# Scores of ten chunks from rounded parts of q and k, stacked on 120 rows of the array

### What does this kernel compute?

```python
for t in range(S):                                   # attention, per batch and head
    m_new = np.maximum(f_gate[:, :, t] + m, i_gate[:, :, t])
    f_stab = np.exp(f_gate[:, :, t] + m - m_new)
    i_stab = np.exp(i_gate[:, :, t] - m_new)
    m = m_new
    C = f_stab * C + i_stab * np.einsum('bhd,bhe->bhde', vt, kt)
    n = f_stab * n + i_stab * kt
    h_tilde = np.einsum('bhde,bhe->bhd', C, qt)
    denom = np.maximum(np.abs((n * qt).sum(-1)), 1.0)
    y[:, :, t] = sigmoid(o_gate[:, :, t]) * h_tilde / denom
# x is y with its heads side by side: (4, 768, 320)
h = x.transpose(0, 2, 1) @ U @ V                     # U 768x32, V 32x768
u = x + h.transpose(0, 2, 1)
out = u + np.maximum(u @ w_ch1, 0.0) @ w_ch2         # 320 -> 1280 -> 320
```

### What does the change do?

For ten chunks (4 and 5 of batch 1, 2 to 5 of batches 2 and 3) `scores` no longer reads the fp32 tile. Four transfers bring q and k raw onto 120 partitions (`load_parts`): rows 0 to 39, 40 to 79 and 80 to 119 hold three copies of the head dimension, split at the partition boundaries that the engines use. ScalarE rounds all 120 rows to fp32r (`high_qk`, two instructions), and VectorE overwrites 40 rows of k and 40 rows of q with the low parts (`low_qk`, four instructions). One fp32r matmul for each head over 120 rows then gives low k by high q, high k by high q and high k by low q. The raw and rounded tiles lie in memory that other things use at other times: the rounded one over chunks 2 to 4 of `x_parts`, so that the `split_x` steps of those chunks move to the end of the batch. The fp32 tile still gets q for `fade`.

```diff
--- before.py
+++ after.py
@@ -52,6 +52,16 @@
 HELD = range(1, TB)
 WARM = 4
 
+
+
+IN_PARTS = 2
+WITH_PARTS = [(b, c) for b in range(1, B) for c in range(4 if b == 1 else IN_PARTS, NC)]
+
+
+
+LOW_K, LOW_Q = (0, D), (P // 2, P // 2 + D)
+ROWS = ((LOW_K, (0, D)), ((D, P // 2), (0, P // 2 - D)), (LOW_Q, (0, D)), ((LOW_Q[1], 3 * D), (P // 2 - D, D)))
+
 GAP = ("gap",)
 
 
@@ -59,6 +69,18 @@
     if c < NC:
         return b, c
     return (b + 1, c - NC) if b + 1 < B else None
+
+
+def in_parts(b, c):
+    return (b, c) in WITH_PARTS
+
+
+def split_qk(b, c):
+
+    if not in_parts(b, c):
+        return [], [], []
+    low = [("qk_lo", b, c, i) for i in range(4)]
+    return [("qk_hi", b, c)], low[0:2], low[2:4]
 
 
 def on(kind, at, *more):
@@ -147,6 +169,7 @@
             steps += [("lift", b, c)]
     later = at_chunk(b, c + PRING)
     exps = [on("decay", later, part) for part in range(QUARTERS)]
+    hi, lo_k, lo_q = split_qk(b, c + IN_PARTS)
     if c == NC - 1:
         return steps + exps[0] + exps[1] + exps[2] + exps[3]
     if (b, c) == (1, 0):
@@ -156,9 +179,13 @@
         steps += exps[0] + exps[1] + exps[2] + [GAP] + exps[3]
         return steps + [("fade", b, c + 2), ("mask", b, GRING), ("split_u", 0)]
     steps += [GAP, ("unturn", b, c), ("combine", b, c)] + exps[0] + exps[1]
-    steps += [GAP, ("weigh", b, c + 1, 0), ("weigh", b, c + 1, 1)] + exps[2] + exps[3] + [GAP, ("finish", b, c), GAP]
-    steps += [("fade", b, c + 2)] if c + 2 < NC else []
-    return steps + [GAP] + ([("split_x", b, i) for i in ((0, 1) if (b, c) == (1, 1) else (c,))])
+    steps += [GAP, ("weigh", b, c + 1, 0), ("weigh", b, c + 1, 1)] + exps[2] + exps[3]
+    if c == NC - 2:
+
+
+        return steps + [("split_x", b, 2), GAP, ("finish", b, c), ("split_x", b, 3), GAP, GAP, ("split_x", b, c)]
+    steps += [GAP, ("finish", b, c), GAP, ("fade", b, c + 2), *hi, GAP, *lo_k, GAP, *lo_q]
+    return steps + [("split_x", b, i) for i in {(1, 1): (0, 1)}.get((b, c), (c,) if c < IN_PARTS else ())]
 
 
 
@@ -319,9 +346,16 @@
         warm = h_hi[:, 0, 0:P]
 
 
-        x_parts = sb("x_parts", [P, NC - 1, 2, DM], F32R)
-        spread = x_parts[:, :, :, :].rearrange("p c i n -> p (c i n)")[:, 0:S]
-        future = sb("future", [P, P], F32R)
+        x_cols = (NC - 1) * 2 * DM
+        x_flat = sb("x_flat", [P, x_cols + P], F32R)
+        x_parts = x_flat[:, 0:x_cols].rearrange("p (c i n) -> p c i n", c=NC - 1, i=2)
+        spread = x_flat[:, 0:S]
+        future = x_flat[:, x_cols:x_cols + P]
+
+
+
+        qk_raw = scratch[:, 2 * DM:2 * DM + 4 * PAIRS * P].rearrange("p (a i g t) -> p a i g t", a=2, i=2, t=P)
+        qk_parts = x_flat[:, x_cols + P - 4 * PAIRS * P:x_cols + P].rearrange("p (a i g t) -> p a i g t", a=2, i=2, t=P)
         future_raw = x_sb[:, 1, 0:P]
         ones_at = sb("ones_at", [P, P], F32R)
         out_sb = scratch[:, 0:2 * DM].rearrange("p (i n) -> p i n", n=DM)
@@ -385,6 +419,9 @@
         g_in = [sem(f"g_in{i}") for i in range(GRING)]
         g_masked = sem("g_masked")
         scored = sem("scored")
+        qk_raw_in = sem("qk_raw_in")
+        qk_hi_made = sem("qk_hi_made")
+        qk_split = sem("qk_split")
         decay_exp = sem("decay_exp")
         weighed = sem("weighed")
         valued = sem("valued")
@@ -427,6 +464,10 @@
         def qk_arrived(eng, b, c):
             eng.wait_ge(qk_in[c % RING], b * (32 * NC // RING) + 32 * (c // RING + 1))
 
+        def parts_before(b, c):
+
+            return WITH_PARTS.index((b, c))
+
         def kv_arrived(eng, b, c):
             eng.wait_ge(kv_in[c % RING], b * (16 * NC // RING) + 16 * (c // RING + 1))
 
@@ -475,9 +516,16 @@
                 sp.dma_start(gate_parts[:, :, 0, at], gates[:, :, at]).then_inc(gates_in[n], 16)
 
             def load_qk(b, c):
+                n = 1 if in_parts(b, c) else 2
                 for half in range(2):
-                    sp.dma_start(qk[lanes(half), c % RING].rearrange("p i g t -> p (i g t)"), qk_heads[b * NC + c, half]
-                                 ).then_inc(qk_in[c % RING], 16)
+                    sp.dma_start(qk[lanes(half), c % RING, 0:n].rearrange("p i g t -> p (i g t)"),
+                                 qk_heads[b * NC + c, half, :, 0:n * PAIRS * P]).then_inc(qk_in[c % RING], 16)
+
+            def load_parts(b, c):
+
+                for (r0, r1), (c0, c1) in ROWS:
+                    sp.dma_start(qk_raw[r0:r1].rearrange("p a i g t -> p a (i g t)"),
+                                 qk_heads[b * NC + c, :, c0:c1].rearrange("a d x -> d a x")).then_inc(qk_raw_in, 16)
 
             def load_kv(b, c):
                 sp.dma_start(kv[:, c % RING], kv_rows[b * NC + c]).then_inc(kv_in[c % RING], 16)
@@ -622,6 +670,16 @@
                     reload(b, a[0])
                     if b == 0:
                         load_rest(a[0])
+                elif kind == "split_lo" and a[0] == WPIECES - 1:
+                    sp.wait_ge(w_split, WPIECES)
+                    load_parts(*WITH_PARTS[0])
+                elif kind == "qk_lo" and a[1] == 3:
+
+
+                    n = parts_before(b, a[0]) + 1
+                    if n < len(WITH_PARTS):
+                        sp.wait_ge(qk_split, 4 * n)
+                        load_parts(*WITH_PARTS[n])
                 elif kind == "finish":
                     reload_o(b, a[0])
                 elif kind == "down" and a[2] == 1:
@@ -761,6 +819,14 @@
                 else:
                     act.wait_ge(w_down_in[i - UP_PIECES], 16)
                 act.activation(hi, raw, ACT.Copy).then_inc(w_hi_made, 1)
+
+            def high_qk(b, c):
+                act.wait_ge(qk_raw_in, 64 * (parts_before(b, c) + 1))
+
+
+                act.wait_ge(scored, b * NC + c)
+                for half in range(2):
+                    act.activation(qk_parts[0:3 * D, half], qk_raw[0:3 * D, half], ACT.Copy).then_inc(qk_hi_made, 1)
 
             act.wait_ge(table_cleared, 1)
             act.activation(table[:, 0:1], table[:, 1:2], ACT.Exp)
@@ -811,9 +877,13 @@
                     high(use, h_hi[:, a[1]], bank(use, BT), ACT.Relu)
                 elif kind == "split_hi":
                     split_high(*a)
+                elif kind == "qk_hi":
+                    high_qk(b, *a)
                 elif kind == "split_x":
                     c = a[0]
                     act.wait_ge(x_made, b * NC + c + 1)
+                    if c >= IN_PARTS:
+                        act.wait_ge(scored, b * NC + NC)
                     act.activation(x_parts[:, c, 0], x_sb[:, c], ACT.Copy).then_inc(x_hi_made, 1)
 
         @blk_.tensor
@@ -865,13 +935,21 @@
                           stop=True).then_inc(cols_turned, 1)
 
             def scores(b, c):
-                qk_arrived(pe, b, c)
+                if in_parts(b, c):
+                    pe.wait_ge(qk_split, 4 * parts_before(b, c) + 4)
+                else:
+                    qk_arrived(pe, b, c)
                 if (b, c) != (0, 0):
 
 
                     pe.wait_ge(weighed, b * (2 * NC) + 2 * c)
                 for p in range(PAIRS):
                     for half in range(2):
+                        if in_parts(b, c):
+                            both = qk_parts[0:3 * D, half]
+                            last = pe.matmul(ps_scores[half][:, p * P:(p + 1) * P], both[:, 1, p], both[:, 0, p],
+                                             start=True, stop=True)
+                            continue
                         last = pe.matmul(ps_scores[half][:, p * P:(p + 1) * P], qk[lanes(half), c % RING, 1, p],
                                          qk[lanes(half), c % RING, 0, p], start=True, stop=True)
                 last.then_inc(scored, 1)
@@ -1252,6 +1330,13 @@
 
                 dve.wait_ge(out_done[c % 2], b * (16 * NC // 2) + 16 * (c // 2 + 1))
                 dve.tensor_tensor(out_sb[:, c % 2], bank(use, DM), u_rows[:, c], ALU.add).then_inc(mlp_done, 1)
+
+            def low_qk(b, c, i):
+                half = i % 2
+                dve.wait_ge(qk_hi_made, 2 * parts_before(b, c) + 1 + half)
+                at, kind = (slice(*LOW_K), 1) if i < 2 else (slice(*LOW_Q), 0)
+                dve.tensor_tensor(qk_parts[at, half, kind], qk_raw[at, half, kind],
+                                  qk_parts[at, half, kind].bitcast(F32), ALU.subtract).then_inc(qk_split, 1)
 
             def split_low(i):
                 raw, hi, lo = weight_piece(i)
@@ -1311,6 +1396,8 @@
                     result(b, a[0], a[1])
                 elif kind == "split_lo":
                     split_low(*a)
+                elif kind == "qk_lo":
+                    low_qk(b, *a)
                 elif kind == "keep" and b == 0:
                     keep_state(b, *a)
 
```

### Where does the old version spend its time?

One profiled execution on the slowest core, in us unless ns is written; L12 is line 12 of the kernel. 1 busy time (PEld: TensorE's weight loads), 2 busy tenths in 40 slices (PEclk: granted clock), 3 DMA queues, 4 the chain that ended last, 5 costly groups with the idle time before them and its releaser, 6 DMA issues.

```text
span 367.2 us, 7691 instructions
## 1 busy us (share of the span) xinstructions
PE 356.7 (97%) x3096; PEld 326.2 (89%) x3096; DVE 189.1 (51%) x405; ACT 147.0 (40%) x372; POOL 90.7 (25%) x111
## 2 busy tenths in 40 slices
PE   8999989999999999999999999999999999999996
PEld 6877766899999989899999989899999989999996
DVE  7947886955544553745445553735444534431321
ACT  5535665763543532543443532543443202320310
POOL 3343424832331140413322140423321000000000
PEclk9558989999999999999999999999999999999999
DMA  5859899545334160435334160433000000001001
GB/s 155 256 146 284 250 309 317 155 144 166 134 107 149 59 217 20 149 91 165 131 109 149 65 212 18 149 91 108 21 20 2 15 9 31 0 20 36 2 18 38
DMA packets 23019, 41.45 MB, mean 113 GB/s; under 512 B 3160, under 2 KB 13032, under 8 KB 22984
## 3 DMA queue, kind: packets, MB, share of 16 engines
q1 hardware_dynamic: 22984, 40.96, 35.8%
HBM read 36.87 MB, written 4.09 MB: 112 GB/s over the span
## 4 chain that ended last, share of the span: by engine, by line
PE 84%; issue 6%; DVE 4%; ACT 2%; POOL 1%; DMA 1%; SPq 0%; POOLq 0%; DVEq 0%; ACTq 0%
PE ps_mlp L1017 9%; PE ps_mlp L998 9%; PE ps_mlp L1018 9%; PE ps_mlp L1019 9%; PE ps_mlp L1000 7%; PE ps_mlp L999 7%; PE ps_scores L875 7%; PE ps_y L887 6%; PE ps_mlp L1004 4%; PE ps_mlp L1003 4%; PE ps_y L902 3%; PE ps_y L911 2%; PE ps_update L927 2%; PE ps_mlp L850 1%; PE ps_mlp L984 1%
## 5 line engine op out<-in xcount | busy, mean ns | idle before, releaser
L1243 DVE SCALAR_TENSOR_TENSOR h_lo<-ps_mlp,h_hi 128x384 fp32r<-128x384 f32 x80 | 44.5, 556 | 64.9 <-ACT h_hi L755 64.9
L755 ACT ACTIVATE h_hi<-ps_mlp 128x384 fp32r<-128x384 f32 x80 | 39.2, 490 | 95.3 <-PE ps_mlp L1004 95.2
L1017 PE MATMUL ps_mlp<-w_down_hi,h_hi 128*128 128x320 f32 x230 | 72.9, 317 | 0.7 <-DVE ut_lo L1238 0.4
L1018 PE MATMUL ps_mlp<-w_down_lo,h_hi 128*128 128x320 f32 x230 | 70.9, 308 | 0.0
L1019 PE MATMUL ps_mlp<-w_down_hi,h_lo 128*128 128x320 f32 x230 | 70.8, 308 | 0.0
L998 PE MATMUL ps_mlp<-ut_hi,w_up_hi 128*128 128x384 f32 x160 | 57.3, 358 | 0.2 <-DVE h_lo L1243 0.2
L1000 PE MATMUL ps_mlp<-ut_hi,w_up_lo 128*128 128x384 f32 x160 | 53.7, 336 | 0.0
L999 PE MATMUL ps_mlp<-ut_lo,w_up_hi 128*128 128x384 f32 x160 | 53.7, 336 | 0.0
L676 POOL TENSOR_TENSOR y_sb<-y_sb,den 128x320 f32<-128x320 f32 x24 | 17.9, 745 | 135.3 <-DVE den L1209 135.3
L749 ACT ACTIVATE probs<-g_max,gate_cols 128x128 f32<-128x128 f32 x144 | 45.1, 391 | 0.1
L1017 PEld LDWEIGHTS ps_mlp<-w_down_hi,h_hi 128*128 128x128 f32 x230 | 43.1, 188 | 1.8 <-DVE ut_lo L1238 1.4
(11 more groups left out here) (118 smaller groups left out, 526.8 us busy)
## 6 DMA issues: line engine op xcount, KB each, us to landing
g_max<-gate_rows SPq DMA_DIRECT2D x18, 512.0 KB, 3.7
kv<-kv_rows SPq DMA_DIRECT2D x24, 324.0 KB, 4.4
qk<-qk_heads SPq DMA_DIRECT2D x48, 160.0 KB
o_sb<-o_rows SPq DMA_DIRECT2D x8, 480.0 KB, 4.4
out<-scratch SPq DMA_DIRECT2D x24, 160.0 KB, 1.8
faded<-state_decays SPq DMA_DIRECT2D x40, 80.0 KB
scratch<-w_down SPq DMA_DIRECT2D x5, 320.0 KB, 8.4
g_max<-w_up SPq DMA_DIRECT2D x3, 320.0 KB, 3.9
```

The costliest lines, as they stand in the source:

```text
L755: act.activation(out_ap, in_ap, func).then_inc(mlp_hi, 1)
L1017: pe.matmul(o, h_hi[:, m, ts], w_down_hi[:, m], start=(m == 0), stop=False)
L1018: pe.matmul(o, h_hi[:, m, ts], w_down_lo[:, m], start=False, stop=False)
L1243: dve.scalar_tensor_tensor(out=h_lo[:, m], in0=bank(use, BT), scalar=0.0, in1=h_hi[:, m].bitcast(F32), op0=ALU.max, op1=ALU.subtract).then ...
```

### How fast was the old version?

| what | before |
|---|---|
| median time | 368.81 us |
| profiled execution, its own time | 369.01 us |
| span of the profiled execution | 367.2 us |
| PE (TensorE) busy | 356.7 us, 97% |
| PEld (weight loads) busy | 326.2 us, 89% |
| DVE (VectorE) busy | 189.1 us, 51% |
| ACT (ScalarE) busy | 147.0 us, 40% |
| POOL (GpSimd) busy | 90.7 us, 25% |
| mean granted TensorE clock | 0.967 |
| HBM read, written | 36.87 MB, 4.09 MB |

### What did the forecast say?

TensorE, busy for 59.61 of 60 us, was taken to bound the stretch with the ten chunks. 368.8 - 4.4 (shorter scores) + 0.5 (stalls) = 364.9 us, range 362.3 to 368.8.

### Faster or slower?

The kernel now needs 1.7% more time.

The changed kernel takes 375.05 us (median of four runs, 374.72 to 378.51) where the kernel before takes 369.12 us in the same comparison: a ratio of 1.0174, 95% interval 1.0101 to 1.0246. It is slower by about 6 us. The profiled execution took 374.99 us.

A forecast was written before the change was run, and what follows sets the result against it.

The forecast's parts named there:

- the charge of 0.5 us for stalls: Ten chunks: two ScalarE roundings in a row hold back those freeing three banks; 0.5 us in all for short stalls.
- its strongest rival: Raw q and k 1.5 us late in seven chunks; ScalarE stands, TensorE waits: 8 us, 373 us; slower by over 1% 0.12.
- lead of 6 us from request to rounding: Raw q and k are asked for after the last chunk's low parts, some 6 us ahead of the rounding.
- 0.75 MB forecast: Transfers of raw q and k: they add about 0.75 MB a chunk.
- The added instructions: Per chunk, two ScalarE roundings about 1.05 us each, four VectorE subtractions about 0.65 us each, fitting into idle time.
- The matmul term: TensorE scores: eight fp32r passes, about 0.75 us a chunk against 1.19; 0.44 us less each, 4.4 us in all.

The follow-up runs named there:

- the matmuls alone: The changed kernel with raw parts brought in, rounded and split only once, nine chunks multiplying stale data, against the kernel before: 367.12 us, ratio 0.994.

### Why was the prediction wrong?

The prediction was 364.9 us: 368.8 us, less 4.4 us saved by shorter scores, and 0.5 us more for stalls. The kernel took 375.05 us, against 369.12 us before (ratio 1.0174, 1.0101 to 1.0246).

**The main cause is that ScalarE waits in its in-order queue for the raw q and k.** 0.98 MB a chunk can be asked for only when the low parts of the chunk before are made, since there is one raw tile. In the six chunks that follow another one closely it lands 7.5 to 8.7 us after the start of the last of its four issues. ScalarE stood for it 18.2 us in six waits, one for each of these chunks; the roundings of the channel mixing behind it came late, VectorE's low parts after them, and TensorE stood. With every instruction and every transfer kept, but the roundings and low parts reading a tile that stands still, the kernel took 369.39 us; with the wait for the transfer kept but only one of the four transfers, a third of the bytes, repeated for each chunk, it took 369.57 us. The wait for the arrival is therefore worth 5 to 7 us (4.9 us between the traces, 5.9 to 7.0 us by the ratios), and it is the size, in bytes and number of transfers, that makes it late. TensorE's own waits say the same: from 104 us to the end they differ between the change and the kernel with the standing tile by 3.5 us, all of it for low parts.

**The step that failed is the charge of 0.5 us for stalls, which put the arrival of the transfers at nothing.** The prediction named their bytes beside DMA engines that are busy for 0.38 of their time, and charged nothing for when they land; the arrival alone cost 5 to 7 us. It named the right mechanism as its strongest rival, with seven chunks 1.5 us late and 373 us, and gave "slower" a chance of only 0.12; six came late, by 3.0 us on average (18.2 / 6). Its lead of 6 us from request to rounding was about right: where nothing is late the six chunks have 5.2, 6.4 and 9.0 us, twice each. What it had wrong is how long 0.98 MB takes: 8.6 to 9.8 us from the first issue to the landing. The DMA engines' share of 0.38 over the stretch before says nothing of that, and neither does the highest rate that the page before shows in a slice, 317 GB/s, by which the raw parts alone would move in 3.1 us. In five of the six arrivals the whole core moved 152 to 176 GB/s, with the DMA engines busy for 0.72 to 0.85 of the time. The kv, decay and q rows of the same chunk are asked for right behind the raw parts and share the engines with them; how much of the slow landing is due to that, and how much to the shape of the four transfers, no run separates. The added bytes were also a little more than the 0.75 MB forecast, 0.82 MB a chunk (8.19 MB in ten). The Trainium skill, in DMA: Bandwidth & Descriptors, section Specifications, gives an HBM limit of about 358 GB/s for a core; as an estimate from it the raw parts would take 2.7 us, and the measured 8.6 to 9.8 is what counts.

**The added instructions also cost more than was charged.** The prediction had their durations right (1.05 us a rounding; 0.69 us a low part where 0.65 was estimated) and their load fits in the idle time, but in half of the chunks the low parts are made just ahead of the scores that read them. With the roundings and low parts done from data brought in once, the kernel took 370.29 us, against 367.12 us with the matmuls alone: 3 us with intervals of about 1.5 us on both, 1.6 us between the traces. Before five of the ten scores the weight loads stood up to 0.4 us, and eight matmuls after such a wait took 0.94 us and not 0.84.

**The order of the other work was left out of the sum.** The change adds gaps to a chunk and moves the rounding of x, so the program that spreads the channel-mixing units puts one mix unit right behind two weighings where it stood right ahead of them, in two batches; its bank is freed only after both, and TensorE stood 1.1 us each time. The new order with fp32 scores took 370.92 us, 0.6% (0.3 to 0.9%) over the kernel before.

**The matmul term was right in kind and near in size.** The forecast was 0.44 us less a chunk, 4.4 us in all. Eight fp32r matmuls over 120 rows take 0.84 us back to back where the sixteen fp32 passes took 1.09 us and 0.1 us to enter: 3.5 us in ten chunks. Between the same order with fp32 and with fp32r scores it is 3.3 us by the traces and 4.4 us by the ratios (1.006 to 0.994, with intervals of about 1.2 us on both).

Together, by the traces: 1.5 us for the order, -3.3 us for the matmuls, 1.6 us for the added instructions, -0.2 us (nothing) for the traffic, and 4.9 us for the arrival. That makes the 4.6 us from the first of the ten chunks to the end; it must, since each kernel adds one thing to the last, and with one trace of each the single terms are good to about one and a half microseconds by estimate, from how far they lie from the ratios (1.5 against 2.2, 3.3 against 4.4, 1.6 against 3). The rest of the 5.8 us between the two spans is the head of the kernel, which varies. What stays open is whether a second raw tile would keep the gain: none was tried, and with all the added instructions and transfers in place but no wait for the arrival, the gain is too small to be measured here (ratio 0.9985, 0.9944 to 1.0025).

### What carries over to other kernels?

Work moved to idle engines isn't priced by their idle share: look at what each added instruction waits for, because an in-order engine that stands for a transfer holds back everything behind it. For a single buffer, add up the round (request, landing, every reader) and compare it with the time between uses. The highest rate of a profile gives only a lower bound for the landing: here it was 317 GB/s, and while the raw parts were on their way the core moved about half of that. The Trainium skill's advice to double-buffer (Trainium Kernel Development and Optimization, section Best Practices) is about this, and no run here shows what it would bring. And when steps are spread by a program, time the new order by itself: here it alone cost 0.6%.

### What did the runs show of the hardware?

Eight fp32r matmuls of 128 columns over 120 rows took 0.84 us back to back, 0.105 us each, against 0.136 us (1.09 / 8) for an fp32 one of two passes, with the heads divided between two 40-row tiles: three products in one fp32r matmul gain only a quarter over the fp32 ones. The same eight took 0.94 us right after TensorE's weight loads had stood 0.32 us for their operands, at a granted clock of 1.00.

Four transfers of 0.98 MB together took 8.6 to 9.8 us from the first issue to the landing, and in five of six cases the whole core moved 152 to 176 GB/s meanwhile with its DMA engines busy for 0.72 to 0.85 of the time (in the sixth 113 GB/s and 0.51). The page's highest slices reach 317 GB/s before and 320 after. In the two kernels with all these transfers the kv rows of 324 KB took 6.4 and 6.2 us to land (median of 24), with and without a reader of the raw parts, against 4.4 us before.
